# Attention feeding a routed mixture of experts: stores of x on another queue, and differently cut loads

### What does this kernel compute?

```python
factor = 4
q_d = q.reshape(B, H, Sd, factor, D).mean(axis=3)      # k_d, v_d alike
out_up = np.repeat(sm_attn(q_d, k_d, v_d), factor, axis=2)
mask = np.abs(pos[:, None] - pos[None, :]) < factor
scores = np.where(mask, scale * np.matmul(q, k.transpose(0, 1, 3, 2)), -1000000000.0)
out_local = np.matmul(softmax(scores), v)
x = (out_up + out_local).transpose(0, 2, 1, 3).reshape(B * S, H * D)
logits = x @ w_gate                 # greedy assignment, 288 tokens per expert
out[mask] = np.maximum(x[mask] @ w1[e], 0.0) @ w2[e]
h = x @ w_in
return (np.maximum(h, 0.0) + alpha * np.minimum(h, 0.0)) @ w_out
```

### Which lines change?

The kernel differs in three places. The stores of x are issued by ScalarE, as a step of the list: in round t that of item t-3, ahead of the flips of the round; there are three slots instead of two, and SyncE no longer waits for the stores. The queries and keys come a whole head per transfer (576 positions, 16 transfers per batch), with a semaphore per pair of heads, and a pair is loaded again as soon as it has been turned. The values of the local items come in 12 transfers per batch: the first and the last tile each with 64 rows, for which the keys of these tiles are clamped to the sequence, and one transfer per head for the eight tiles between, whose source is an overlapping access pattern. With clamped keys the pads of keys and values are gone, and GpSimd builds the three masks with twelve selects of 64 by 64 and one copy.

```diff
+            if 0 <= t - 3 < NU and items[t - 3][0] == "local":
+                self.steps.append(("store", t - 3, 0))
             if 0 <= t < NU:
                 self.steps += [("flip", t, g) for g in range(self.turns(t))]
...
-    TAIL = (NT - 1) * TILE - PAD
+    KEYS = [min(max(i * TILE - PAD, 0), S - W) for i in range(NT)]
+    XS = 3
...
-    xs = sb("xs", [GROUP, 2, DM], F32)
+    xs = sb("xs", [GROUP, XS, DM], F32)
...
-    qk_in = [sem("qk_in0"), sem("qk_in1")]
+    qk_in = [sem(f"qk_in{hp}") for hp in range(HP)]
...
-    def load_half(e, dst, src, b, half):
-
-        heads = slice(half * H // 2, (half + 1) * H // 2)
-        for r in range(R):
-            e.dma_start(dst[:, r, heads], src[b, heads, r * T:(r + 1) * T].rearrange("h p d -> p h d")
-                        ).then_inc(qk_in[half], 16)
+    def load_pair(e, dst, src, b, hp):
+
+        for h in (2 * hp, 2 * hp + 1):
+            e.dma_start(dst[:, :, h], src[b, h].rearrange("(r p) d -> p r d", p=T)).then_inc(qk_in[hp], 16)
...
     def load_windows(e, b):
-        for i in range(NT):
-            lo, hi = (PAD if i == 0 else 0), min(W, S - (i * TILE - PAD))
-            s0 = i * TILE - PAD + lo
-            for g in range(2):
-                e.dma_start(vw[64 * g + lo:64 * g + hi, b % 2, i, :].rearrange("p (h d) -> p h d", d=D),
-                            vt[b, g, s0:s0 + hi - lo]).then_inc(vw_in[b % 2], 16)
+
+        for g in range(2):
+            rows = slice(64 * g, 64 * g + 64)
+            for i in (0, NT - 1):
+                e.dma_start(vw[rows, b % 2, i, :].rearrange("p (h d) -> p h d", d=D), vt[b, g, KEYS[i]:KEYS[i] + W]
+                            ).then_inc(vw_in[b % 2], 16)
+            for hp in range(HP):
+                first = v[b, 2 * hp + g, KEYS[1]:KEYS[1] + W]
+                between = bass.AP(tensor=first.tensor, offset=first.offset, ap=[[D, W], [TILE * D, NT - 2], [1, D]])
+                e.dma_start(vw[rows, b % 2, 1:NT - 1, hp * D:(hp + 1) * D], between).then_inc(vw_in[b % 2], 16)
...
+    def load_next_pairs(e, b):
+
+        for hp in range(HP):
+            e.wait_ge(flipped, PLAN.flipped("qk", b - 1, (1, hp, 1)))
+            load_pair(e, qn, q, b, hp)
+            load_pair(e, kn, k, b, hp)
 
     def sync(e):
-        load_half(e, qn, q, 0, 0)
-        load_half(e, qn, q, 0, 1)
-        load_half(e, kn, k, 0, 1)
+        load_pair(e, qn, q, 0, 0)
+        load_pair(e, qn, q, 0, 1)
+        for hp in range(2, HP):
+            load_pair(e, qn, q, 0, hp)
+            load_pair(e, kn, k, 0, hp)
         load_v(e, 0)
-        e.wait_ge(pads_made, 5)
         load_windows(e, 0)
+        e.wait_ge(pads_made, 2)
         e.dma_start(wg[:, :, 0:E], w_gate.rearrange("(c p) e -> p c e", p=128)).then_inc(wg_in, 16)
...
+        load_next_pairs(e, 1)
         e.wait_ge(pooled_v, 2)
         load_v(e, 1)
-        for b in range(B):
...
-        for s in x_stored:
-            e.wait_ge(s, 16 * (B * NG // 2))
+        for b in range(B - 1):
+            e.wait_ge(applied, b * NG)
+            load_windows(e, b + 1)
+            if b + 2 < B:
+                load_next_pairs(e, b + 2)
                 e.wait_ge(pooled_v, 2 * (b + 2))
                 load_v(e, b + 2)
...
     def scalar(e):
-        load_half(e, kn, k, 0, 0)
-        e.wait_ge(pads_made, 2)
+        load_pair(e, kn, k, 0, 0)
+        load_pair(e, kn, k, 0, 1)
+        e.wait_ge(pads_made, 1)
...
             elif kind == "exp":
                 act_exp(e, u)
+            elif kind == "store":
+                store_x(e, u // NI, ITEMS[u][2])
...
-                if l >= 2:
-
-                    e.wait_ge(x_stored[l % 2], 16 * (l // 2))
+                if l >= XS:
+
+                    e.wait_ge(x_stored[l % XS], 16 * (l // XS))
```

More of the change, by code:

```diff
@@ L204, in attention @@
     logits_out = sem("logits_out")
-    x_stored = [sem("x_stored0"), sem("x_stored1")]
+    x_stored = [sem(f"x_stored{i}") for i in range(XS)]
     emptied_sem = {"dve": emptied_dve, "act": emptied_act, "x": x_out}
@@ L305, in pe_qk @@
         t, hp, c = unit
[L306 to L307 removed]
+        if (t, c) == (0, 0):
+            e.wait_ge(qk_in[hp], 16 * 4 * (b + 1))
         pe_bank_free(e, "qk", b, unit)
@@ L348, in pe_scores @@
                 for a in range(2):
-                    keys = slice((2 * x + a) * TILE, (2 * x + a) * TILE + W)
+                    tile = 2 * x + a
+                    queries, keys = slice(tile * TILE, tile * TILE + W), slice(KEYS[tile], KEYS[tile] + W)
                     for g in range(2):
@@ L352, in pe_scores @@
                         last = nc.tensor.matmul(bank[64 * a:64 * a + 64, g, hp * W:(hp + 1) * W],
-                                                qT[rows, pb, hp, keys], kT[rows, pb, hp, keys],
+                                                qT[rows, pb, hp, queries], kT[rows, pb, hp, keys],
                                                 start=False, stop=True, skip_group_check=True)
@@ L662, in gpsimd @@
         band = consts["pool_steps"]
-        one = mask[:, 1, 0, :]
         at = [0]
@@ L673, in keep @@
                                          channel_multiplier=per_row))
-        done(nc.gpsimd.memset(one, 0.0))
-        for a in range(2):
-            rows = slice(64 * a, 64 * a + 64)
-            keep(one[rows], 0, [[1, W]], -1)
-            keep(one[rows], 2 * PAD, [[-1, W]], 1)
-        for variant, heads in ((0, slice(0, H)), (2, slice(0, H)), (1, slice(1, H))):
-            n = heads.stop - heads.start
-            done(nc.gpsimd.tensor_copy(mask[:, variant, heads, :], one.unsqueeze(1).to_broadcast([128, n, W])))
-        keep(mask[0:64, 0], -PAD, [[0, H], [1, W]], 0)
-        keep(mask[64:128, 2], S - TAIL - 1, [[0, H], [-1, W]], 0)
+        done(nc.gpsimd.memset(mask[:, :, 0, :], 0.0))
+        for variant, tiles in enumerate(((0, 1), (2, 3), (NT - 2, NT - 1))):
+            for a, tile in enumerate(tiles):
+                rows = slice(64 * a, 64 * a + 64)
+                ahead = tile * TILE - KEYS[tile]
+                keep(mask[rows, variant, 0, :], PAD - ahead, [[1, W]], -1)
+                keep(mask[rows, variant, 0, :], PAD + ahead, [[-1, W]], 1)
+        done(nc.gpsimd.tensor_copy(mask[:, :, 1:H, :], mask[:, :, 0:1, :].to_broadcast([128, 3, H - 1, W])))
         done(nc.gpsimd.memset(add_parts[:], 0.0))
@@ L1682, in over @@
             e.wait_ge(attn["logits_out"], attn["logits_last"])
-            for stored in attn["x_stored"]:
-                e.wait_ge(stored, attn["x_stored_last"])
+            for stored, last in zip(attn["x_stored"], attn["x_stored_last"]):
+                e.wait_ge(stored, last)
         moe = experts(nc, logits, w1, w2, w_in, w_out, alpha, x_rows, out, ident, fixed, early, fixed_made, N_CONSTS, SLOTS,
```

47 lines of the change are left out of this document (10 added, 37 removed).

### What does the profiler show before the change?

How to read it: one execution, slowest core, us unless ns; L and a number is a source line. 1 busy time by engine, 2 the same in 40 slices (tenths; PEclk the granted TensorE clock), 3 DMA queues, 4 the chain that set the end, 5 groups by cost and what they waited for, 6 DMA issues and landing times.

```text
span 939.8 us, 19718 instructions
## 1 busy us (share of the span) xinstructions
PE 830.3 (88%) x7471; PEld 743.9 (79%) x7504; DVE 622.3 (66%) x1734; ACT 313.0 (33%) x974; POOL 126.2 (13%) x160
## 2 busy tenths in 40 slices
PE   7674959784169999999999999999999999999996
PEld 6453747563169889999999988898899999999995
DVE  4353545646878987787778666677778777775432
ACT  2552737572134324214214311331242142133111
POOL 5532333420010010011001001100110110020001
PEclk9677988897579999999999999999999999999998
DMA  8555454305236232313024020122122130231000
GB/s 154 118 114 125 122 129 122 85 22 167 87 124 191 81 105 91 90 33 113 12 82 136 9 90 22 61 69 90 51 91 66 57 113 2 90 114 33 1 1 34
DMA packets 124016, 77.52 MB, mean 82 GB/s; under 512 B 65617, under 2 KB 106577, under 8 KB 123921
## 3 DMA queue, kind: packets, MB, share of 16 engines
q1 hardware_dynamic: 118352, 65.43, 25.4%
q0 software_dynamic: 3168, 10.23, 3.5%
q10 hardware_dynamic: 2400, 0.59, 0.3%
HBM read 66.79 MB, written 9.44 MB: 81 GB/s over the span
## 4 chain that ended last, share of the span: by engine, by line
PE 72%; SPq 12%; DVE 6%; DMA 4%; ACT 3%; issue 2%; POOL 0%; ACTq 0%; DVEq 0%; POOLq 0%
PE banks L1013 21%; PE banks L1014 20%; PE banks L1015 20%; SPq L238 8%; SPq L227 4%; DMA x_rows<-xs 3%; PE banks L1031 2%; ACT prob L595 2%; PE banks L1022 1%; PE banks L1057 1%; PE banks L1018 1%; PE banks L1019 1%; PE banks L408 1%; DVE win L1429 1%; PE banks L313 1%
## 5 line engine op out<-in xcount | busy, mean ns | idle before, releaser
L1523 ACT CAST hid<-act 128x256 fp32r<-128x256 f32 (+1 forms) x128 | 55.7, 435 | 323.1 <-DVE act L1353 323.1
L1013 PE MATMUL banks<-xy,win 128*128 128x256 f32 (+1 forms) x480 | 143.6, 299 | 0.0
L1015 PE MATMUL banks<-xy,win 128*128 128x256 f32 (+1 forms) x480 | 142.1, 296 | 0.0
L1014 PE MATMUL banks<-xy,win 128*128 128x256 f32 (+1 forms) x480 | 142.0, 296 | 0.0
L1351 DVE TENSOR_SCALAR neg<-banks,alph 128x256 f32<-128x256 f32 (+1 forms) x128 | 66.1, 517 | 93.0 <-PE banks L1015 80.8
L1013 PE MATMUL banks<-wout,hid 128*128 128x512 f32 x288 | 116.7, 405 | 0.6 <-DVE hid L1359 0.6
L1014 PE MATMUL banks<-wout,hid 128*128 128x512 f32 x288 | 113.2, 393 | 0.0
L1015 PE MATMUL banks<-wout,hid 128*128 128x512 f32 x288 | 112.8, 392 | 0.0
L1013 PEld LDWEIGHTS banks<-xy,win 128*128 128x128 f32 x480 | 91.3, 190 | 4.2
L1014 PEld LDWEIGHTS banks<-xy,win 128*128 128x128 f32 x480 | 91.2, 190 | 3.9
L1015 PEld LDWEIGHTS banks<-xy,win 128*128 128x128 f32 x480 | 91.2, 190 | 0.0
(11 more groups left out here) (210 smaller groups left out, 1779.3 us busy)
## 6 DMA issues: line engine op xcount, KB each, us to landing
raw<-in_moe_w SPq DMA_DIRECT2D x128, 256.0 KB, 3.5
qn<-in_q SPq DMA_DIRECT2D x48, 96.0 KB, 3.0
vn<-in_v SPq DMA_DIRECT2D x4, 1152.0 KB
vw<-in_v SPq DMA_DIRECT2D x64, 64.0 KB
raw<-in_moe_w_in SPq DMA_DIRECT2D x16, 256.0 KB, 3.8
raw<-in_moe_w_out SPq DMA_DIRECT2D x16, 256.0 KB, 3.8
kn<-in_k SPq DMA_DIRECT2D x42, 96.0 KB, 2.4
x_rows<-xs SPq DMA_DIRECT2D x16, 232.0 KB
```

The lines of the kernel that those rows point to most:

```text
L1013: nc.tensor.matmul(out_ap, a_hi, b_hi, start=start, stop=False)
L1014: nc.tensor.matmul(out_ap, a_lo, b_hi, start=False, stop=False)
L1015: return nc.tensor.matmul(out_ap, a_hi, b_lo, start=False, stop=stop)
L1523: nc.scalar.copy(hid[:, (FC + j) % 3, 0, 0:CHUNK[k]], act[:, j % 2, 0:CHUNK[k]]).then_inc(h_hi, 1)
```

### How long did it take before?

| what | value |
|---|---|
| median of 3 runs | 942.75 us (941.55 to 943.62) |
| the profiled execution | 941.47 us |
| its span | 939.8 us |
| mean granted TensorE clock | 0.934 of full speed |
| PE busy | 830.3 us (88%) |
| DVE busy | 622.3 us (66%) |
| ACT busy | 313.0 us (33%) |
| DMA | 77.52 MB, mean 82 GB/s |
| transfers of the page's part 6 in the attention stage | queries 48 and keys 48 of 96 KB, windows 64 of 64 KB, 8 of 61 KB and 8 of 57 KB, values 4 of 1152 KB, x 16 of 232 KB and 4 of 224 KB |

### What happened to the run time?

Change in run time: -4.3%.

The changed kernel takes 901.22 us (median of 4 runs, 898.83 to 906.42) where the kernel before takes 942.82 in runs beside it: a ratio of 0.9567, with an interval of 0.9522 to 0.9612. Measured again among the experiments it took 898.03 (897.17 to 901.78; ratio 0.9512, 0.9498 to 0.9527). The forecast was 898.2, in a range of 886 to 922.

A forecast was written before the change was run, and what follows sets the result against it. It took SyncE's queue, where slow window transfers delay stores and loads, to bound attention. Terms -0.8 - 10.3 - 2.0 - 37.0 - 1.2 + 6 + 2 = -43.3 took 941.47 to 898.2 us; own range 886 to 908, with rivals 886 to 922.

The forecast's parts named there:

- start: Start of attention: TensorE's 0.81 us wait for keys after its filling matmuls goes, as pairs signal sooner; -0.8 us.
- first window, waits and clock: Batch 1's loads: TensorE's waits of 4.9 and 5.4 us go (-10.3), and some slow-clock time (-2.0).
- opening steps: Three attention steps stalled by the copy of x: from 49.91 us together to 12.9, so -37.0 us.
- ScalarE's stores on the path: ScalarE issues 20 stores behind exps and ahead of bank copies; +6 us, bounds 0 and 27.
- late values of batch 3: SyncE's loads need 38 us per batch against a window of 35.4; only batch 3's values near their time; +2 us.
- seam: From attention to experts: SyncE loads weights without awaiting the last stores; VectorE's 1.16 us wait goes; -1.2 us.
- What blocked SyncE goes: 9.43 + 3.46: SyncE's window issues: two slow ones become ordinary, saving 11.6 us per batch; SyncE reaches batch 1's loads at 26.1 us.
- tightest cover: Values of batch 1 for GpSimd: the 11.6 us gained covers the 10.3 needed by only 1.3 us.
- The 20 to 12 count earns nothing of its own: SyncE's windows: merged transfers priced at twice an ordinary issue, 13.2 us per batch; the gain is the removed block.
- Both rivals in which they hold ScalarE: Stores on ScalarE's queue: held for a while, 919 us, chance 0.06; or ScalarE shut out of issuing, 1017, chance 0.05.
- Only issue time is saved: Rival: stores late by their own transfer, so moving them saves only 7.6 us of issue; 933.9 us, chance 0.04.
- Loads become the bound: Rival: SyncE's loads exceed the batch window and values come late; 919 us at worst, halfway 909; chance 0.22.

The follow-up runs named there:

- the run again: The changed kernel measured once more with no edit, for a second profile: 898.03 us, ratio 0.9512.
- the loads alone: The changed kernel with stores back among SyncE's loads, two slots, and SyncE's wait for all stores before the weights: 907.06 us, ratio 0.9606.
- halves: The changed kernel with queries and keys in 24 transfers of 96 KB a batch, waited for and signalled by halves: 904.26 us, ratio 0.9614.
- the kernel with two slots: The changed kernel with two slots for x instead of three: 900.37 us, ratio 0.954.

### Why the prediction held, and where it did not

**The time** was right: 898.2 against 901.22 and 898.03. The mechanism in outline was, too: SyncE's queue was the bound, its windows were what blocked it, and the opening steps gave the gain. But several terms were off, and offset each other, so that the time came this close is in part luck. Against the two profiled executions (the second is that of the run again):

| term | predicted | measured | second profile |
|---|---|---|---|
| start | -0.8 | +0.2 | -1.6 |
| first window, waits and clock | -12.3 | -6.5 | -5.7 |
| opening steps | -37.0 | -37.2 | -37.2 |
| ScalarE's stores on the path | +6 | at most +0.9, in the one undisturbed batch | +0.1 |
| late values of batch 3 | +2 | 0 felt by TensorE | 0 |
| stretch with the stall for nothing shown | none | +8.0 | +6.6 |
| seam | -1.2 | -1.26 | -1.26 |
| experts | 0 | +1.2 | 0.0 |

The measured terms come to -34.7 of the 35.05, and to -39.1 of 39.7 in the second profile; the rest lies behind the third opening step.

**Opening steps.** Right in size, and wrong in the cause that the text gave first. It put the 37.0 us under the stores, as a matter of their place in SyncE's queue. Alone, the move gave 14.8 us and left two steps of 16 us, now for late keys; the loads alone gave 36.8 and opening steps of 4.4. So the loads in SyncE's queue were the root. The windows of 61 and 57 rows, the second link of the same argument, are a part of it: undone, with four more transfers, they cost 15.1.

**Windows.** The step that failed is "What blocked SyncE goes: 9.43 + 3.46". The text said that a part of the 9.43 was the backlog of earlier loads, and then counted all of it as gone. Some 9 to 11 us a batch stayed (16.5 to 19.4 less 12 x 0.66), because the merged windows wait for the values' transfer ahead of them. The price of an undisturbed merged window was at its lower bound, 0.66 and not 1.32; the two errors together make 16.5 to 19.4 us a batch where 13.2 was said. SyncE so came to batch 1's loads at 28.74, not 26.1, and the text's own sign, no issue of batch 1's windows above 2 us, failed: the longest took 4.69.

**First window.** The keys' wait of 4.9 us went. The values were said to land near 49.0 and landed at 54.52: 0.9 us of that is a later issue, 4.6 a longer transfer, 14.0 for the 9.4 that I took over from the old profile. There the same windows that I removed had kept the engines free for the values. The "tightest cover" of 1.3 us was the right place to look, and it failed: TensorE waited 2.8 us (6.2 in the second profile). By the text's own signs that shows loads as the bound. The clock was not "near 1.0 from 42 us on" either: it was 0.50 until 47 us.

**"The 20 to 12 count earns nothing of its own"** is refuted twice, by 9.0 and by 11.9 us. That the queries and keys save no issue time (12.5 us a batch either way) is refuted too: 11.7 against 14.6 for batch 1, and some 10 us of time, shape and signals together. I took the loads' lead of half a window for slack that would swallow a few us a batch. There is none: 3 us more issue in each of the first batches became 9 of time in three windows.

**Stores on ScalarE.** The 20 issues took 0.25 us each in the median and 0.51 at most, so nothing held them, in spite of SyncE's backlog. Nor does the +0.9 of the table point at them: TensorE's one wait of 1.0 us in that stretch is put down to a copy of VectorE's. Both rivals in which they hold ScalarE fall, the slower one (1017) with them. The Trainium skill, "Perfetto Trace Analysis", section "DMA Instruction — HWDGE (DVE, Sync)", has the generator locked for one instruction at a time; if it held a store up, then by no more than these 0.51 us. A copy of x and its store on ScalarE's timeline, to set beside the earlier trace rows: there x copied by 70.92 was stored at 83.90, 13 us later, here x copied by 73.48 is stored at 75.21, 1.7 later:

```profile
72.88 0.60 ACT L624 COPY xs<-banks 116x512 f32<-116x512 f32 x1
...
75.21 0.25 ACTq L252 DMA_DIRECT2D x_rows<-xs  x1
```

**The rivals.** "Only issue time is saved" was wrong for the kernel before, by 14.8 against 7.6 us. But once the loads are light, moving the stores and adding a slot saves 9.0, of which the slot is some 2.3 and the seam some 2: what is left is no more than the 7.6 of that rival. So the rule of the Trainium skill, "DMA: Bandwidth & Descriptors", section "Issuing engines are not separate DMA queues", by which another issuer saves the issue time, fits here as soon as the windows no longer hold the queue for 25 us; my row against it, 13 us of delay for two stores, measured the stuck windows. "Loads become the bound" gave a time that was too long, but each experiment that made loads 3 to 8 us a batch longer moved the time by 9 to 15 us: the changed kernel stands at that edge.

**Start and seam.** The first turning starts at 8.71 instead of 9.38, and TensorE is still 0.7 us ahead at 24.10 (24.79 before). Then the gain is lost with the clock, which is at 0.50 from 24 us on, and before the change only from 26. In the second profile it is back at 1.00 by 35 us, and the start gains 1.6. The seam came as said.

### What carries over to other kernels?

When many things are late behind one queue, look for the transfer in it that uses few engines, and price what it shelters as well as what it blocks: the transfer that ran alone ahead of it will share the engines when it goes, and what is issued behind that one waits in its place. Undoing each part alone tells its price; moving one victim to another queue only shows the next victim. And where one queue issues all loads of a loop with no slack, every transfer saved counts, so merge, and put the transfer that is needed first, or that uses the engines worst, where nothing hurried stands behind it.

### What did the runs show of the hardware?

The share of the DMA engines that a transfer keeps busy went with its number of rows. A window of 61 rows moved 18 GB/s at a share of 0.08 of sixteen engines, and 72 rows alone a share of 0.80; in 64 and 8 rows the same bytes moved, with windows beside them, at 197 to 201 GB/s and a share above 1 (a share above 1 can only come from packets whose times overlap, so it is no exact count of busy engines). The Trainium skill, "DMA: Bandwidth & Descriptors", section "Why a DMA increments its semaphore by 16 and not by 1", states that a transfer gets the largest number up to 16 that divides the outermost sizes of both its sides. An estimate from that rule: 61 rows get one engine, 72 twelve and 64 sixteen, which is 0.06, 0.75 and 1, and the traces agree within the other traffic.

A share near 1 is not full rate: values in 2 KB runs beside windows in 256 B runs moved 117 to 139 GB/s in the single microseconds from 46 to 50 at shares of 0.9 to 1.2, less than the 186 to 190 of the values alone.

TensorE's stall of 3 us with no releaser stood at the same instruction in both profiles of the changed kernel, in a stretch with a DMA share near 1, and behind it the granted clock was 0.50, the 1.2 GHz level, for 9 to 13 us. The traces point at late instructions. A DMA queue that the profile calls "instruction" (q8) moves 60 transfers of 16 KB in the run, about one for every 250 of TensorE's 14,975 matmuls and weight loads. In each of the four waits of over 2 us with no releaser, TensorE goes on 2.8 to 3.1 us after such a transfer starts to move: at 123.17 and 121.59 in the two profiles of the changed kernel (transfers at 120.04 and 118.78), at 50.92 with the loads alone (47.84), at 133.24 with halves (130.16). Each of these transfers came after some 420 to 530 matmuls and weight loads without one. A gap of some 460 passed without such a wait in the kernel with two slots, so the gap alone does not decide it. No run changed these transfers; the cause, and why they came late, stay open.
